# Router logits in full precision, in four 32-wide column groups

### Which function is being tuned?

```python
def _attn_ref(q, k, v, lam):                      # 2 batches, 8 heads, 768 positions, 64 wide
    ...
    for b in range(nb):                           # blocks of 64 positions
        intra = np.einsum('bhic,bhjc->bhij', qb, kb) * Dmask[None]
        intra = np.einsum('bhij,bhjd->bhid', intra, vb)
        inter = np.einsum('bhid,bhde->bhie', qb * lam_pow[None], kv_state)
        out[:, :, sl] = intra + inter
        ...
def _moe_ref(x, w_in, w_out):                     # x is 1536 x 512, d_ff = 2048
    h = np.maximum(x @ w_in, 0.0)
    return (h * h @ w_out).astype(np.float32)

def _moe2_ref(x, w_gate, w_output_gate, w1, w2):  # 8 experts, w1 512 x 1024, w2 1024 x 512
    logits = x @ w_gate
    e_idx = np.argmax(logits, axis=1)
    logits_s = logits - logits.max(-1, keepdims=True)
    probs = np.exp(logits_s)
    probs /= probs.sum(-1, keepdims=True) + 1e-09
    gate_w = probs[np.arange(N), e_idx]
    eom = 1.0 / (1.0 + np.exp(-(x @ w_output_gate)))
    for e in range(E):
        mask = e_idx == e
        h = np.maximum(x[mask] @ w1[e], 0.0)
        out[mask] = gate_w[mask, None] * eom[mask, e, None] * (h @ w2[e])
```

### Which lines change?

The gate matrix is no longer split: it is used as float32, padded with 16 zero columns to 32. Each of the four 128-row slices of the contraction goes to its own group of 32 columns of TensorE, thus to its own 32 rows of the bank, and they are not added there. The transposed tokens are evicted once, as float32: tiles 0 and 2 by ScalarE, tiles 1 and 3 by VectorE. The sums, now 128 rows, are turned back by four full 128x128 transposes, and VectorE's reduction adds the four groups. The splitting of the gate matrix before the MLP is gone.

```diff
-        yT_lo = at("yT_lo", [P, J, BW], F32R, x_at + HALFB)
-        yT_hi = at("yT_hi", [P, J, BW], F32R, h_at)
+        yT = at("yT", [P, J, BW], F32, x_at)
+        yT_last = at("yT_last", [P, J, BW], F32, h_at)
...
-        wg = new("wg", [P, J, 2 * E])
-        wg_parts = new("wg_parts", [P, J, 2, 2 * E], F32R)
-        logT = new("logT", [4 * E, BW])
+        wg = new("wg", [P, J, 4 * E])
+        logT = new("logT", [P, BW])
...
-                act.wait_ge(wg_in, 16)
-                nc.scalar.copy(wg_parts[:, :, 0, :], wg[:, :, :]).then_inc(wghi_ok, 1)
...
                 act.wait_ge(y_tr, BT * blk + r + 1)
-                nc.scalar.copy(x[:, 0, 0, :, r * P:(r + 1) * P], heads(2 + r % 2)).then_inc(yThi_ok, 1)
+                nc.scalar.copy(yT[:, :, r * P:(r + 1) * P], heads(2 + r % 2)).then_inc(yT_act, 1)
...
                 act.wait_ge(logit_mm, blk + 1)
-                nc.scalar.copy(logT[:, :], bank[bk][0:4 * E, :]).then_inc(logT_ok, 1)
+                nc.scalar.copy(logT[:, :], bank[bk][:, :]).then_inc(logT_ok, 1)
...
                     elif kt in (1, 2):
-                        for r in (2 * kt - 2, 2 * kt - 1):
-                            tile_T(blk - 1, r)
+                        tile_T(blk - 1, 2 * kt - 2)
...
                 act.wait_ge(y_tr, ET + r + 1)
-                nc.scalar.copy(yT_hi[:, :, r * P:(r + 1) * P], heads(4 + r)).then_inc(yThi_ok, 1)
+                nc.scalar.copy(yT_last[:, :, r * P:(r + 1) * P], heads(4 + r)).then_inc(yT_act, 1)
...
-                dve.wait_ge(wghi_ok, 1)
-                nc.vector.tensor_tensor(wg_parts[:, :, 1, :], wg[:, :, :], wg_parts[:, :, 0, :].bitcast(F32),
-                                        ALU.subtract).then_inc(wglo_ok, 1)
...
-            def tile_lo(blk, r):
-                dve.wait_ge(yThi_ok, BT * blk + r + 1)
-                own = x[:, 0, :, :, r * P:(r + 1) * P]
-                nc.vector.tensor_tensor(own[:, 1], heads(2 + r % 2), own[:, 0].bitcast(F32), ALU.subtract).then_inc(yTlo_ok, 1)
+            def tile_T(blk, r):
+                dve.wait_ge(y_tr, BT * blk + r + 1)
+                nc.vector.tensor_copy(yT[:, :, r * P:(r + 1) * P], heads(2 + r % 2)).then_inc(yT_dve, 1)
 
             def block_logits(blk, bk):
 
                 dve.wait_ge(logit_tr, blk + 1)
                 nc.vector.tensor_reduce(logits[:, BT * blk:BT * (blk + 1), :],
-                                        bank[bk][:, 0:BT * 4 * E].rearrange("p (t c e) -> p t e c", t=BT, c=2),
+                                        bank[bk][:, :].rearrange("p (t j e) -> p t e j", t=BT, j=J)[:, :, 0:2 * E, :],
                                         AX.X, ALU.add).then_inc(logit_ok, 1)
 
...
-            def last_lo(r):
-                cols = slice(r * P, (r + 1) * P)
-                dve.wait_ge(yThi_ok, ET + r + 1)
-                nc.vector.tensor_tensor(yT_lo[:, :, cols], heads(4 + r), yT_hi[:, :, cols].bitcast(F32),
-                                        ALU.subtract).then_inc(yTlo_ok, 1)
+            def last_T(r):
+                dve.wait_ge(y_tr, ET + r + 1)
+                nc.vector.tensor_copy(yT_last[:, :, r * P:(r + 1) * P], heads(4 + r)).then_inc(yT_dve, 1)
...
                     last.then_inc(down_mm, 1)
 
             def logits_back(bk):
-                for r in range(BT):
-                    last = nc.tensor.transpose(bank[bk][:, r * 4 * E:(r + 1) * 4 * E], logT[:, r * P:(r + 1) * P],
-                                               ident[0:4 * E, 0:4 * E])
-                last.then_inc(logit_tr, 1)
+                transposes(bk, logT, logit_tr)
 
             def tile_T(blk, r):
                 pe.wait_ge(*rows_copied(blk, r))
                 if r >= 2:
-                    pe.wait_ge(yTlo_ok, BT * blk + r - 1)
+                    pe.wait_ge((yT_act, yT_dve)[r % 2], 2 * blk + 1)
                 elif blk > 0:
                     pe.wait_ge(logit_ok, blk)
                 transposes(2 + r % 2, y_sb[:, r, :], y_tr)
 
-            def tile_logits(blk, bk, hi, lo):
-
-                pe.wait_ge(yTlo_ok, BT * (blk + 1))
-                pe.wait_ge(wglo_ok, 1)
-                for a, rows in enumerate((hi, lo)):
-                    for j in range(J):
-                        last = nc.tensor.matmul(bank[bk][0:4 * E, :], wg_parts[:, j, :, :].rearrange("p c e -> p (c e)"),
-                                                rows[:, j, :], start=(a == 0 and j == 0), stop=(a == 1 and j == J - 1))
+            def tile_logits(blk, bk, rows):
+                pe.wait_ge(yT_act, 2 * (blk + 1))
+                pe.wait_ge(yT_dve, 2 * (blk + 1))
+                pe.wait_ge(wg_in, 16)
+                for j in range(J):
+                    last = nc.tensor.matmul(bank[bk][j * 4 * E:(j + 1) * 4 * E, :], wg[:, j, :], rows[:, j, :],
+                                            start=True, stop=True)
                 last.then_inc(logit_mm, 1)
 
...
                         if kt == 4:
-                            tile_logits(blk - 1, 3, x[:, 0, 0], x[:, 0, 1])
+                            tile_logits(blk - 1, 3, yT)
...
-            tile_logits(EB, 6, yT_hi, yT_lo)
+            tile_logits(EB, 6, yT_last)
...
-        "moe2_w_gates": np.concatenate([moe2_w_gate, moe2_w_output_gate], axis=1).reshape(dm // P, P, -1).transpose(1, 0, 2),
+        "moe2_w_gates": np.concatenate([moe2_w_gate, moe2_w_output_gate, np.zeros((dm, 16), np.float32)], axis=1).reshape(dm // P, P, -1).transpose(1, 0, 2),
```

More of the change, by code:

```diff
@@ L61, in early_count @@
         return EARLY_PIECES.index((e, i)) + 1
-    assert B * D == P and J == PAIRS and U * B == BT and NC % U == 0 and H == E and BW == 512 and PW == F2 == KP * DM and KT == 2 * PIECES
+    assert B * D == P and J == PAIRS and J * 4 * E == P and U * B == BT and NC % U == 0 and H == E and BW == 512 and PW == F2 == KP * DM and KT == 2 * PIECES
     rows_dram = nc.dram_tensor("x_rows", (N + 1, DM), F32).ap()
@@ L260, in build @@
         y_mm = sem("y_mm")
-        y_act, y_dve, rows_out, early_rows, y_tr, yThi_ok, yTlo_ok, logit_mm, logit_ok = (
-            sem(s) for s in ("y_act", "y_dve", "rows_out", "early_rows", "y_tr", "yThi_ok", "yTlo_ok", "logit_mm", "logit_ok"))
+        y_act, y_dve, rows_out, early_rows, y_tr, yT_act, yT_dve, logit_mm, logit_ok = (
+            sem(s) for s in ("y_act", "y_dve", "rows_out", "early_rows", "y_tr", "yT_act", "yT_dve", "logit_mm", "logit_ok"))
         logT_ok, logit_tr = sem("logT_ok"), sem("logit_tr")
@@ L268, in build @@
         slot_mm, slots_ok, scale_mm, scales_ok, end_ok = (sem(s) for s in ("slot_mm", "slots_ok", "scale_mm", "scales_ok", "end_ok"))
-        in_tile_ok, wghi_ok, wglo_ok = (sem(s) for s in ("in_tile_ok", "wghi_ok", "wglo_ok"))
+        in_tile_ok = sem("in_tile_ok")
         raw_e_in = [sem(f"raw_e_in{i}") for i in range(PIECES)]
@@ L672, in _ @@
                 mlp(blk)
-            for r in (0, 1):
-                last_T(r)
+            last_T(0)
             relu_half(0)
-            for r in (2, 3):
-                last_T(r)
+            last_T(2)
             hidden_hi(0, 0)
@@ L924, in mlp @@
                     elif kt in (1, 2):
-                        for r in (2 * kt - 2, 2 * kt - 1):
-                            tile_lo(blk - 1, r)
+                        tile_T(blk - 1, 2 * kt - 1)
                     elif kt == 5:
@@ L983, in _ @@
                 mlp(blk)
-            for r in range(BT):
-                last_lo(r)
+            for r in (1, 3):
+                last_T(r)
             hidden_lo(0, 0)
```

### What did one profiled run look like?

How to read it: one execution, slowest core, us unless ns; L and a number is a source line. 1 busy time by engine, 2 the same in 40 slices (tenths; PEclk the granted TensorE clock), 3 DMA queues, 4 the chain that set the end, 5 groups by cost and what they waited for, 6 DMA issues and landing times.

```text
span 528.3 us, 8868 instructions
## 1 busy us (share of the span) xinstructions
PE 515.8 (98%) x2980; PEld 426.1 (81%) x2981; DVE 276.4 (52%) x459; ACT 202.2 (38%) x329; POOL 72.9 (14%) x80
## 2 busy tenths in 40 slices
PE   8999999999999999999999999999999999999994
PEld 8887888888878888887888887878888888778883
DVE  7777444443422222254566465836574849882331
ACT  1445443433422222253343353127273638752120
POOL 8860000000000000000000200311212232221000
PEclk9999999999999999999999999999999999999998
DMA  8973323221200000271232426243756647931000
GB/s 328 406 289 101 120 83 117 79 80 64 97 1 0 2 0 1 93 266 40 81 119 83 156 84 236 65 153 128 261 161 230 219 182 243 351 147 27 20 20 2
DMA packets 27220, 67.85 MB, mean 128 GB/s; under 512 B 3312, under 2 KB 3312, under 8 KB 27188
## 3 DMA queue, kind: packets, MB, share of 16 engines
q1 hardware_dynamic: 24404, 59.30, 32.4%
q0 software_dynamic: 2640, 7.61, 4.1%
q10 hardware_dynamic: 144, 0.52, 0.2%
HBM read 59.02 MB, written 9.44 MB: 130 GB/s over the span
## 4 chain that ended last, share of the span: by engine, by line
PE 95%; DVE 1%; issue 1%; DVEq 1%; POOL 0%; ACT 0%; POOLq 0%
PE bank L1154 25%; PE bank L1239 25%; PE bank L1332 17%; PE bank L1319 15%; PE bank L1128 5%; PE bank L1139 3%; PE bank L1202 2%; PE bank L1192 1%; PE bank L1266 1%; PE bank L1214 1%; PE bank L1165 1%; DVE wexp L1092 1%; DVE h2T L966 0%; DVEq L1092 0%; DVEq L1101 0%
## 5 line engine op out<-in xcount | busy, mean ns | idle before, releaser
L1154 PE MATMUL bank<-x,win 128*128 128x512 f32 x576 | 139.3, 392 | 0.0
L1239 PE MATMUL bank<-wout,hsplit 128*128 128x512 f32 x576 | 137.4, 389 | 0.0
L1239 PEld LDWEIGHTS bank<-wout,hsplit 128*128 128x128 f32 x576 | 108.1, 188 | 22.4
L1154 PEld LDWEIGHTS bank<-x,win 128*128 128x128 f32 x576 | 107.3, 188 | 22.6 <-issue 0.3
L1332 PE MATMUL bank<-wexp,h2T 128*128 (+1 forms) x384 | 96.4, 399 | 2.3 <-DVE h2T L966 2.3
L1319 PE MATMUL bank<-wexp,xsT 128*128 (+1 forms) x384 | 94.9, 395 | 0.7 <-DVE xsT L905 0.7
L1319 PEld LDWEIGHTS bank<-wexp,xsT 128*128 128x128 f32 x384 | 70.6, 188 | 15.0 <-DVE xsT L905 1.1
L1332 PEld LDWEIGHTS bank<-wexp,h2T 128*128 128x128 f32 x384 | 69.8, 188 | 15.5 <-issue 2.7
L920 DVE TENSOR_TENSOR hsplit<-sq_h,hsplit 128x512 fp32r<-128x512 f32 x48 | 33.3, 693 | 79.0 <-ACT hsplit L624 78.8
L624 ACT CAST hsplit<-sq_h 128x512 fp32r<-128x512 f32 x48 | 29.8, 621 | 87.8 <-PE bank L1239 81.8
L915 DVE TENSOR_TENSOR sq_h<-bank,relu_h 128x512 f32<-128x512 f32 x48 | 33.1, 690 | 57.5 <-ACT relu_h L615 57.5
(11 more groups left out here) (183 smaller groups left out, 387.8 us busy)
## 6 DMA issues: line engine op xcount, KB each, us to landing
raw_e<-in_moe_w SPq DMA_DIRECT2D x64, 512.0 KB, 4.6
kv_n<-in_kv_rows SPq DMA_DIRECT2D x12, 512.0 KB, 7.0
qk_t<-in_qk_cols SPq DMA_DIRECT2D x11, 512.0 KB, 6.7
raw_in<-in_moe_w_in SPq DMA_DIRECT2D x16, 256.0 KB, 2.9
raw_out<-in_moe_w_out SPq DMA_DIRECT2D x16, 256.0 KB, 2.6
x_rows<-y_sb SPq DMA_DIRECT2D x12, 256.0 KB, 2.7
x_early<-y_sb SPq DMA_DIRECT2D x8, 256.0 KB, 2.9
qk_t<-in_qk_cols ACTq DMA_DIRECT2D x1, 512.0 KB, 3.4
```

The source lines that it names most:

```text
L1154: last = nc.tensor.matmul(bank[kt % 2][:, :], win[:, kt, a, j, :], x[:, blk, c, j, :], start=(j == 0 and (a, c) == THREE[0]), stop=(j == J ...
L1239: last = nc.tensor.matmul(bank[4 + r][:, :], hsplit[:, kt % 2, a, r * P:(r + 1) * P], wout[:, kt, c, :], start=(kt == 0 and (a, c) == THRE ...
```

### How long did it take before?

| | before |
|---|---|
| time, median of 3 runs | 530.94 us (530.9 to 531.03) |
| the profiled execution's own time | 530.03 us |
| its span | 528.3 us |
| TensorE matmuls busy | 515.8 us (98%) |
| VectorE busy | 276.4 us (52%) |
| ScalarE busy | 202.2 us (38%) |
| chain of waits on TensorE | 95% |
| mean granted TensorE clock | 0.997 |
| TensorE busy, 100 to 300 us | 200.0 of 200 us |
| ScalarE and VectorE busy, 100 to 300 us | 65.8 and 81.3 us |

### Faster or slower?

Run time stayed within half a per cent, down by 0.49%.

The changed kernel takes 528.14 us (median of 6 runs, 527.76 to 528.89) against 530.92 us for the kernel before (6 runs, 530.35 to 531.04): ratio 0.9951, 95% interval 0.9939 to 0.9964. A later comparison on one chip, with 5 runs of the changed kernel and 15 of the one before, gave 528.47 and 530.78 us, ratio 0.9953 (0.9939 to 0.9966). The gain is 2.3 to 2.8 us, 0.5%.

What follows compares the result with a forecast made beforehand. TensorE was taken to bound the kernel, so only its own time counts. A block gains 0.93 us less 0.09 us, three times 2.5 us, taken as 2 us after losses: 529.0 us, range 526.8 to 532.0.

Steps and rivals of the forecast that it cites:

- The prediction's sum of costs: Per block of 512 tokens: 0.93 us gained at the logits, 0.09 us lost on transposes; net 0.84 us, three times 2.5 us.
- That only TensorE's own time counts: Where the change acts, TensorE is busy 98% of the span; halving evictions on ScalarE and VectorE stays off the path.
- The price of a full-precision instruction: Logits matmuls, priced from the attention: about 465 ns per 512-column instruction in one group, eight of them 3.7 us a block.
- That the overlap would reach four: Logits matmuls in four column groups stream at once, making 3.7 us a block into 0.93 us.
- The strongest fear: Logits: second instructions wait for their still-held group, groups hardly overlap; 3.7 us a block, near 536.7 us; slower had 0.14.
- The other rival: Logits: overlap stays at two, costing 1.86 us a block, nothing won; about 531.2 us; within 0.2% had 0.24.
- The transposes back: Turning the logit sums back: each transpose grows from 108 to 129 ns, costing 0.09 us a block.
- The loss at the edges: Filling and draining four groups, and successive instructions on one group, cost part of the 2.5 us gain, leaving 2 us.

### Why was the prediction right, and where its terms were off?

The main cause of the gain is that four full-precision matmuls, each in its own 32 columns of TensorE, stream at the same time. The step that makes a block's logits then takes 1.00 us on TensorE instead of 1.86 us. The work on both sides of it takes 0.19 us longer, and the work around the transposes that turn the sums back 0.15 us less, so that a block gains 0.82 us and three blocks 2.5 us. The kernel went from 530.92 to 528.14 us, and in a second comparison from 530.78 to 528.47 us. With everything else of the change kept and the four slices put into a single group the step took 3.55 us and the kernel 535.75 us; with two groups it took 1.84 us and the kernel 530.85 us, the time before the change. So the number of groups at work decides whether this change loses 5 us, does nothing or wins 2.3.

The prediction's sum of costs (0.84 us a block, 2.5 us in all, before 0.5 us was taken off for losses at the edges) has the size of what the timelines show, and its forecast of 529.0 us lies 0.9 us above the first comparison's 528.14 us. In part that is luck: the losses at the edges were twice as large, and a price of the matmuls that was too high and a cost of the transposes that was really a gain made up for it.

- **That only TensorE's own time counts** was right. TensorE was busy 98% of the span before, and ScalarE and VectorE about a third and two fifths of the stretch from 100 to 300 us. With the double evictions and the splitting of the gate matrix put back beside the new matmuls the kernel took 528.65 us against 528.47 us without them, ratios to before of 0.9954 and 0.9953 with intervals of +-0.0013.
- **The price of a full-precision instruction** was estimated from the attention, where sixteen instructions of 128 columns, spread over two groups, start the next work after 0.93 us: 58 ns each, 465 ns for 512 columns in a group, 3.7 us for a block, 0.93 us in four groups. That two groups had run at once there was read from the program's order and not shown by the rows; without overlap the same 58 ns would have meant 232 ns for 512 columns. The run with one group decides it: its loads come 0.43 us apart, and the runs with one, two and four groups (3.55, 1.84 and 1.00 us) give 3.40 us of streaming, 425 ns an instruction, and a fixed 0.15 us. By 425 ns the attention's sixteen would take 0.85 us, so that 0.08 us of their 0.93 us were not streaming, and scaling by columns carried them along; what they are was not isolated. The prediction's error here (0.08 us too much) and the fixed part nearly cancel: 0.93 foreseen, 1.00 measured. The Trainium skill, FP8 and Floating Point Precision, section TensorE Precision Notes, has true FP32 as four passes through the array. By that rule two instructions of 425 ns would be four passes of about 213 ns each (an estimate); the split 512-column matmuls of the MLP start 227 ns apart here (2.72 us for twelve), and no run shows the passes themselves.
- **That the overlap would reach four**, from rows that showed only two, was the open step, and it held: 3.40/4 + 0.15 us. The Trainium skill, TensorE: Matmul & The Clock Gate, section Measured speedup vs the span model, gives 2.38x for three column tiles. Here four gave 3.55/1.00 = 3.55x and two 1.93x, the fixed part included; no run had three.
- **The strongest fear**, that the second instruction of each matmul goes to a group that the first still holds, so that the groups hardly overlap (536.7 us), did not come true. The trace has all eight weight loads over in 0.16 us, four matmul instructions running together, and the other four coming in together some 0.4 us later. The price put on no overlap was sound, though: the run that forces it took 535.75 us. The other rival, an overlap of two and nothing won (531.2 us foreseen), is what the run with two groups measured: 530.85 us.
- **The transposes back** were charged 0.09 us a block more, by dividing busy time by count (129 against 108 ns). That has the wrong sign. From the first of the four to the next work it was 0.36 us for 32x32 and 0.35 us for 128x128, since the longer tails overlap what follows, and the `down` ahead of them and the `up` behind them took 0.09 and 0.06 us less than around the 32x32 ones. So the full transposes gained 0.15 us a block, while their busy total rose from 1.3 to 1.8 us.
- **The loss at the edges** was taken as about 0.5 us in all. It is 0.15 us in the step, 0.09 us ahead of it and 0.10 us in the `up` behind it, three times: 1.0 us. The 0.08 us a block of the price (0.2 us in all) and the 0.24 us a block of the transposes (0.7 us) make up for it.
- **The sum against the whole kernel.** The three steps gain 2.5 us, the medians 2.3 and 2.8 us. What makes the 0.5 us between the two comparisons was not isolated; runs of one kernel lie up to 1.8 us apart, and the start of the MLP varied between 41.87 and 42.95 us over six profiles. From that start to the work behind the third block's step the profiles give 289.3 us before the change and 286.9 us after it, 2.4 us less. From the same start to the kernel's end it is 486.4 and 484.4 us, 2.0 us less. So 0.4 us are given back behind the steps, among the products of the experts, where the change alters no instruction. All five other profiles, the ones with one and two groups too, take 0.2 to 0.5 us longer there than the one profile of the kernel before; whether that profile was quick there by chance stays open.

### What carries over to other kernels?

A product with few output columns uses few of TensorE's columns (32 of 128 in each of these matmuls). If its contraction has several slices, put each slice in its own column group and let a later reduction add them. Four groups turned full precision from 3.55 to 1.00 us here, below the 1.86 us of the split form, and two would only have broken even. To price such a step, read distances from start to start, not the busy time divided by the count, and take in the work ahead of it and behind it: here these edges cost 0.19 us a block, and 0.15 us came back around transposes whose busy time had grown.

### What did the runs show of the hardware that was not expected?

- Going in and out of the full-precision matmuls on 32 columns costs something, whatever the number of groups: the twelve `down` matmuls ahead take 2.81 us with four, two and one group, and 2.72 us ahead of the split ones, which also use 32 columns. The weight loads do not start ahead of time there: with the change the first load and the first matmul of the logits both start at 154.91 us; before the change the loads began at 153.63 us, 0.22 us ahead of their matmuls. The Trainium skill, TensorEngine Tiling (Array Packing), section Key Properties, says that a change of the tiling mode drains TensorE; the late first load agrees with it, but no run here isolates the drain. The same 0.09 us with one group shows that it isn't the number of groups that costs. The timeline of weight loads after the change, with the idle time and its reason in brackets:

```profile
154.91 0.16 PEld L1249 LDWEIGHTS bank<-yT,wg 128*32 128x32 f32 x8 [0.35 <-issue]
155.91 0.30 PEld L1141 LDWEIGHTS bank<-x,win 128*128 128x128 f32 x2 [0.84 <-issue]
```

- Loads for different column groups over the same 128 rows were not held up by the matmuls in flight: eight in 0.16 us, with four matmuls under way. In a single group two loads came at once and each further one 0.43 us after the last.
- A transpose of 32x32 takes TensorE as long as one of 128x128 when four are issued in a row (0.36 and 0.35 us), and more with its surroundings: the work ahead of and behind the 32x32 ones took 0.15 us longer.
- An eviction of 128 partitions x 512 takes ScalarE as long as one of 32 partitions x 512: 0.59 us against 0.58 us for the copy of the sums, so the four times larger block of sums was free on that side too:

```profile
155.91 0.58 ACT L582 COPY logT<-bank 32x512 f32<-32x512 f32 x1 [1.18 <-PE bank L1266]
```

```profile
156.05 0.59 ACT L579 COPY logT<-bank 128x512 f32<-128x512 f32 x1 [0.35 <-PE bank L1249]
```
